# The filter's complex product on VectorE, with forward products on two column tiles and back products on two row tiles

### What does this kernel compute?

```python
def _attn_ref(x, filt_r, filt_i):          # x: 8 x 2496 x 256
    X = np.fft.rfft(x, axis=1)
    F = (filt_r + 1j * filt_i)[None, :, :]
    Y = X * F
    y = np.fft.irfft(Y, n=x.shape[1], axis=1)
    return y.astype(np.float32)
...
def reference(**kwargs):
    ...
    x = _attn_ref(...).reshape(B * S, D)
    x = _moe_ref(x=x, ...)     # 8 experts, one per token: relu(x @ w1) @ w2, times the gate
    return _moe2_ref(x=x, ...) # the same with a skip test and x added
```

### Which lines change?

The spectrum of a pair of indices moves to another layout: index 2*up in partitions 0 to 47, index 2*up+1 in partitions 64 to 111, real parts in columns 0 to 255 and imaginary parts in columns 256 to 511. The forward products become four of 64 output partitions a step, two for each half, in place of two of 96. VectorE multiplies by both tables in the new layout, then subtracts and adds, so that the complex product is complete. The back products take 64 rows each (real, then imaginary part), the two indices on two row halves and into two PSUM banks; there are four a step as before. The sign of the imaginary table, until now in the back matrices, is multiplied in once by GpSimd. The banks of stages A and D serve as every second pair of stage C's banks, with two further waits.

```diff
     mb = np.zeros((U, 2, N2, 2, N2))
-    mc = np.zeros((U, 2, 2, N2, 2, N2))
+    mc = np.zeros((U, 2, N2, 2, N2))
+    signs = np.zeros((U, N2))
...
-        mc[k1, 0] = cm
-        mc[k1, 1, 0] = sign[:, None, None] * cm[1]
-        mc[k1, 1, 1] = -sign[:, None, None] * cm[0]
-
-    mb = mb.reshape(U, 2, 2, G, PB).transpose(0, 2, 1, 3, 4).reshape(U, PB, PB).transpose(1, 0, 2)
-    mc = mc.reshape(U, 2, PB, 2, 2, G).transpose(0, 1, 2, 4, 3, 5).reshape(U, 2, PB, PB).transpose(2, 0, 1, 3)
-    f = lambda x: np.ascontiguousarray(x, dtype=np.float32)
-    return f(ma), f(mb), f(mc), f(md), rows.reshape(U, PB)
+        mc[k1] = cm
+        signs[k1] = sign
+
+    mb = mb.reshape(U, 2, 2, G, 2, N2).transpose(2, 1, 3, 0, 4, 5).reshape(PB, U, 2, N2)
+    mb = np.concatenate([mb, np.zeros((PB, U, 2, HALF - N2))], axis=3)
+    mc = mc.reshape(U, 2, N2, 2, 2, G).transpose(0, 2, 1, 4, 3, 5).reshape(U, N2, 2, PB)
+    return ma, mb, by_half(mc), md, by_half(signs), rows
+
+
+def by_half(x):
+
+    x = np.concatenate([x, np.zeros((U, HALF - N2, *x.shape[2:]), x.dtype)], axis=1)
+    return np.moveaxis(x.reshape(UP, 2, HALF, *x.shape[2:]), 0, 2).reshape(2 * HALF, UP, *x.shape[2:])
...
-        mb, mc = sb("mb", [PB, U, PB]), sb("mc", [PB, U, 2, PB])
-        fr, fi = sb("fr", [PB, U, D]), sb("fi", [PB, U, D])
+        mb, mc = sb("mb", [PB, U, 2, HALF]), sb("mc", [2 * HALF, UP, 2, PB])
+        fr, fi = sb("fr", [2 * HALF, UP + 1, D]), sb("fi", [2 * HALF, UP, D])
+        sign = sb("sign", [2 * HALF, UP])
...
-        filtered = sb("filtered", [PB, 2, 2, 2 * D])
+        scaled = sb("scaled", [2 * HALF, 2, 2, 2, D])
+        filtered = sb("filtered", [2 * HALF, 2, 2, D])
...
-        pad_ps = [ps(f"p_ad{i}", [PA, 2 * D]) for i in range(2)]
+        p_ad = ps("p_ad", [128, 2, 2 * D])
+        pad_ps = [p_ad[0:PA, i] for i in range(2)]
         p_b = [ps(f"p_b{i}", [128, 2 * D]) for i in range(2)]
-        p_c = [ps(f"p_c{i}", [PA, 2 * D]) for i in range(2)]
+        p_c2 = ps("p_c", [128, 2, 2 * D])
+        p_c = [p_c2[0:PA, i] for i in range(2)]
+
+        c_banks = [x[0:PB, :, 0:D] for x in (p_c2, p_ad)]
...
-                for to, src in ((mb, c_mb), (fr, fr_t), (fi, fi_t), (mc, c_mc)):
-                    sp.dma_start(to[:, lo:hi], src[:, lo:hi]).then_inc(tables_in[i], 16)
+                a, z = lo // 2, hi // 2
+                sp.dma_start(mb[:, lo:hi], c_mb[:, lo:hi]).then_inc(tables_in[i], 16)
+                sp.dma_start(fi[:, a:z], fi_t[:, a:z]).then_inc(tables_in[i], 16)
+                first = a + (i > 0)
+                sp.dma_start(fr[:, first:z + 1], fr_t[:, first:z + 1]).then_inc(tables_in[i], 16)
+                sp.dma_start(mc[:, a:z], c_mc[:, a:z]).then_inc(tables_in[i], 16)
...
+            for i, (lo, hi) in enumerate(U_CHUNKS):
+                at = slice(lo // 2, hi // 2)
+                pool.wait_ge(tables_in[i], 16 * 4)
+                nc.gpsimd.tensor_tensor(fi[:, at], fi[:, at], sign[:, at].unsqueeze(2).broadcast_to(
+                    [2 * HALF, (hi - lo) // 2, D]), ALU.mult).then_inc(fi_signed, 1)
...
-                    nc.scalar.activation(c_out[:, s].rearrange("p u d -> p (u d)"), p_c[up % 2][0:PB],
-                                         ACT.Copy).then_inc(c_copied, 1)
+                    nc.scalar.activation(c_out[:, s], c_banks[up % 2], ACT.Copy).then_inc(c_copied, 1)
...
+                            dve.wait_ge(fi_signed, i + 1)
                     dve.wait_ge(b_done, UP * b + up + 1)
+                    parts = p_b[up % 2][:].rearrange("p (c d) -> p c d", c=2)
+                    both = lambda x: x.broadcast_to([2 * HALF, 2, D])
+                    nc.vector.tensor_tensor(scaled[:, up % 2, 0], parts, fr[:, 0:2] if up == 0 else both(fr[:, up + 1:up + 2]),
+                                            ALU.mult)
+                    nc.vector.tensor_tensor(scaled[:, up % 2, 1], parts, both(fi[:, up:up + 1]),
+                                            ALU.mult).then_inc(b_scaled, 1)
+                    dve.wait_ge(b_scaled, UP * b + up + 1)
                     if past(b, 1) or up >= 2:
                         dve.wait_ge(c_done, UP * b + up - 1)
-                    for n, table in enumerate((fr, fi)):
-                        ins = nc.vector.tensor_tensor(filtered[:, up % 2, n], p_b[up % 2][0:PB],
-                                                      table[:, 2 * up:2 * up + 2].rearrange("p u d -> p (u d)"), ALU.mult)
-                    ins.then_inc(b_filtered, 1)
+                    nc.vector.tensor_tensor(filtered[:, up % 2, 0], scaled[:, up % 2, 0, 0], scaled[:, up % 2, 1, 1], ALU.subtract)
+                    nc.vector.tensor_tensor(filtered[:, up % 2, 1], scaled[:, up % 2, 0, 1], scaled[:, up % 2, 1, 0],
+                                            ALU.add).then_inc(b_filtered, 1)
...
+                if past(b, 1):
+                    pe.wait_ge(c_copied, UP * b - 1)
...
+                    pe.wait_ge(d_copied, GP * b)
...
-                            pe.wait_ge(b_filtered, UP * b + up - 1)
-                        for i in range(2):
-                            u = 2 * up + i
-                            mm = nc.tensor.matmul(p_b[up % 2][0:PB, i * D:(i + 1) * D], mb[:, u], b_in[:, u],
-                                                  start=True, stop=True)
+                            pe.wait_ge(b_scaled, UP * b + up - 1)
+                        for c in range(2):
+                            for i in range(2):
+                                mm = nc.tensor.matmul(p_b[up % 2][i * HALF:(i + 1) * HALF, c * D:(c + 1) * D],
+                                                      mb[:, 2 * up + i, c], b_in[:, 2 * up + i], start=True, stop=True)
                         mm.then_inc(b_done, 1)
                     if up >= 1:
                         v = up - 1
                         pe.wait_ge(b_filtered, UP * b + v + 1)
                         if v >= 2:
                             pe.wait_ge(c_copied, UP * b + v - 1)
-                        for i in range(2):
-                            for n in range(2):
-                                mm = nc.tensor.matmul(p_c[v % 2][0:PB, i * D:(i + 1) * D], mc[:, 2 * v + i, n],
-                                                      filtered[:, v % 2, n, i * D:(i + 1) * D],
-                                                      start=(n == 0), stop=(n == 1))
+                        for c in range(2):
+                            for i in range(2):
+                                at = slice(i * HALF, (i + 1) * HALF)
+                                mm = nc.tensor.matmul(c_banks[v % 2][:, i], mc[at, v, c], filtered[at, v % 2, c],
+                                                      start=(c == 0), stop=(c == 1))
                         mm.then_inc(c_done, 1)
...
-    rows = transform_matrices()[4]
+    rows = transform_matrices()[5]
+    fr, fi = by_half(inputs["filt_r"][rows[:, 0]]), by_half(inputs["filt_i"][rows[:, 0]])
+    fr = np.concatenate([fr[:, 0:1], by_half(inputs["filt_r"][rows[:, 1]])[:, 0:1], fr[:, 1:]], axis=1)
     return {
         "x_t": x,
-        "fr_t": inputs["filt_r"][rows].transpose(1, 0, 2),
-        "fi_t": inputs["filt_i"][rows].transpose(1, 0, 2),
+        "fr_t": fr, "fi_t": fi,
```

More of the change, by code:

```diff
@@ L41 @@
 PB = 2 * N2
+HALF = 64
 GP, UP = G // 2, U // 2
@@ L119, in transform_matrices @@
             rows[0, 1, 0] = N // 2
-        mc[k1, 0] = cm
-        mc[k1, 1, 0] = sign[:, None, None] * cm[1]
-        mc[k1, 1, 1] = -sign[:, None, None] * cm[0]
-    mb = mb.reshape(U, 2, 2, G, PB).transpose(0, 2, 1, 3, 4).reshape(U, PB, PB).transpose(1, 0, 2)
-    mc = mc.reshape(U, 2, PB, 2, 2, G).transpose(0, 1, 2, 4, 3, 5).reshape(U, 2, PB, PB).transpose(2, 0, 1, 3)
-    f = lambda x: np.ascontiguousarray(x, dtype=np.float32)
-    return f(ma), f(mb), f(mc), f(md), rows.reshape(U, PB)
+        mc[k1] = cm
[7 more added lines that the diff above has]
+    return np.moveaxis(x.reshape(UP, 2, HALF, *x.shape[2:]), 0, 2).reshape(2 * HALF, UP, *x.shape[2:])
 def constants():
-    ma, mb, mc, md, _ = transform_matrices()
+    ma, mb, mc, md, sign, _ = transform_matrices()
     i = np.arange(128)
@@ L143, in constants @@
     return {
-        "c_ma": ma, "c_mb": mb, "c_mc": mc, "c_md": md,
+        "c_ma": f(ma), "c_mb": f(mb), "c_mc": f(mc), "c_md": f(md), "c_sign": f(sign),
         "c_ident": f(np.eye(128)), "c_before": f(i[:, None] < i[None, :]),
@@ L242, in build @@
 def build(nc, x_t, fr_t, fi_t, w_gate, w1, w2, w_skip2, w_gate2, w12, w22,
-          c_ma, c_mb, c_mc, c_md, c_ident, c_before, c_tok, c_small, out):
+          c_ma, c_mb, c_mc, c_md, c_sign, c_ident, c_before, c_tok, c_small, out):
     region = [nc.dram_tensor(f"region{m}", [REGION, ROW], F32, kind="Internal").ap() for m in range(2)]
@@ L265, in build @@
         k["tiles"] = small[0:TABLE, 2 * E:2 * E + 1]
-        filter_stage(nc, k, x_t, fr_t, fi_t, w_gate, c_ma, c_mb, c_mc, c_md, c_ident, c_before,
```

(15 more changed lines are left out.)

### What did one profiled run look like?

One profiled execution on the slowest core, in us unless ns is written; L12 is line 12 of the kernel. 1 busy time (PEld: TensorE's weight loads), 2 busy tenths in 40 slices (PEclk: granted clock), 3 DMA queues, 4 the chain that ended last, 5 costly groups with the idle time before them and its releaser, 6 DMA issues. The chain is left out here.

```text
span 2557.3 us, 44646 instructions
## 1 busy us (share of the span) xinstructions
PE 2177.1 (85%) x13061; PEld 1835.9 (72%) x13062; DVE 1132.0 (44%) x2764; ACT 730.6 (29%) x1272; POOL 741.3 (29%) x643
## 2 busy tenths in 40 slices
PE   5999999998479999987999799996991859689786
PEld 2566666666368889887898689896991758578675
DVE  1344443344445455544555455544453424344333
ACT  1222222221133333323333233332330323222221
POOL 0032223332512333422324232332222214142311
PEclk7998998989689999998999899998995879899888
DMA  8865787666311212120121202111020222231211
GB/s 247 240 189 144 209 220 219 187 183 187 83 59 45 80 42 69 35 85 27 42 69 35 87 20 82 34 39 54 29 75 16 76 69 85 69 104 60 87 27 43
DMA packets 170975, 239.70 MB, mean 94 GB/s; under 512 B 21099, under 2 KB 141632, under 8 KB 170479
## 3 DMA queue, kind: packets, MB, share of 16 engines
q1 hardware_dynamic: 119471, 166.73, 22.8%
q0 software_dynamic: 29760, 50.81, 6.3%
q10 hardware_dynamic: 21632, 20.45, 2.8%
HBM read 137.75 MB, written 126.64 MB: 103 GB/s over the span
## 5 line engine op out<-in xcount | busy, mean ns | idle before, releaser
L1290 PE MATMUL mix_p_o<-mix_w_hi,mix_h_hi 128*128 128x256 f32 x1855 | 539.3, 291 | 28.0 <-DVE mix_h_lo L1186 23.0
L1290 PE MATMUL mix_p_o<-mix_w_lo,mix_h_hi 128*128 128x256 f32 x1832 | 519.1, 283 | 0.0
L1290 PE MATMUL mix_p_o<-mix_w_hi,mix_h_lo 128*128 128x256 f32 x1832 | 517.8, 283 | 0.0
L1039 POOL DMA_INDIRECT region<-mix_rows,mix_next_idx x168 | 168.1, 1001 | 744.2 <-DVE mix_rows L1211 636.5
L1290 PEld LDWEIGHTS mix_p_o<-mix_w_hi,mix_h_hi 128*128 128x128 f32 x1855 | 352.2, 190 | 33.9 <-DVE mix_h_lo L1186 24.8
L1266 PE MATMUL mix_p_h<-mix_x_hi,mix_w_hi 128*128 128x512 f32 (+2 forms) x504 | 215.8, 428 | 162.6 <-issue 144.9
L1290 PEld LDWEIGHTS mix_p_o<-mix_w_hi,mix_h_lo 128*128 128x128 f32 x1832 | 348.4, 190 | 2.4
L1290 PEld LDWEIGHTS mix_p_o<-mix_w_lo,mix_h_hi 128*128 128x128 f32 x1832 | 347.3, 190 | 0.0
L1043 POOL DMA_INDIRECT out<-mix_rows,mix_out_idx x252 | 250.0, 992 | 329.4 <-DVE mix_rows L1213 253.2
L442 POOL DMA_INDIRECT region<-rows,idx x192 | 192.2, 1001 | 503.3 <-issue 503.3
L1094 ACT ACTIVATE mix_h_hi<-mix_p_h 128x512 fp32r<-128x512 f32 x252 | 150.6, 597 | 507.0 <-PE mix_p_h L1266 505.6
(11 more groups left out here) (177 smaller groups left out, 3196.9 us busy)
## 6 DMA issues: line engine op xcount, KB each, us to landing
mix_xin<-region SPq DMA_DIRECT2D x65, 520.0 KB, 3.8
stage<-w SPq DMA_DIRECT2D x32, 1024.0 KB, 7.4
stage<-x_t SPq DMA_DIRECT2D x48, 416.0 KB
a_dram<-a_out SPq DMA_DIRECT2D x48, 416.0 KB
c_dram<-c_out ACTq DMA_DIRECT2D x104, 192.0 KB, 2.1
rows<-c_dram SPq DMA_DIRECT2D x48, 416.0 KB
b_in<-a_dram SPq DMA_DIRECT2D x16, 768.0 KB, 9.6
region<-zero_rows SPq DMA_DIRECT2D x16, 520.0 KB, 3.4
```

Of the source, the lines that this page charges most:

```text
L1039: pool.indirect_dma_start(out=region[1], out_offset=bass.IndirectOffsetOnAxis(ap=next_idx[:, par, n:n + 1], axis=0), in_=rows[:, par, n], ...
L1290: mm = nc.tensor.matmul(p_o[n % 2][:, 0:D], h[:, f, tok], w[:, par, at], start=(f == 0 and i == 0), stop=(f == chunks - 1 and i == len(pro ...
```

### What were the times without the change?

| what | value |
|---|---|
| median of 3 runs | 2563.32 us (2539.03 to 2579.15) |
| profiled execution | 2559.03 us, span 2557.3 us |
| TensorE matmul busy | 2177.1 us (85%) |
| VectorE busy | 1132.0 us (44%) |
| ScalarE busy | 730.6 us (29%) |
| GpSimd busy | 741.3 us (29%) |
| granted TensorE clock, mean | 0.904 of full |
| DMA moved | 239.70 MB |

### What happened to the run time?

Change in run time: +2.0%.

| | before | after |
|---|---|---|
| median | 2551.18 us of 4 runs (2532.22 to 2579.15) | 2599.53 us of 4 runs (2589.73 to 2612.86) |
| ratio, 95% interval | | 1.0204 (1.0156 to 1.0252) |
| profiled execution | 2559.03 us, span 2557.3 us | 2606.85 us, span 2604.6 us |
| TensorE matmul busy | 2177.1 us | 2129.2 us |
| VectorE busy | 1132.0 us | 1207.3 us |

The kernel became 2.0% slower, about 48 us by the medians. The ratio is taken from the fast runs alone, so it isn't quite the quotient of the medians. TensorE is busy 48 us less and VectorE 75 us more.

A forecast was written before the change was run, and what follows sets the result against it. TensorE bounds the filter before; after, VectorE bounds nine of thirteen steps. +3 to +4 us a batch, eight times, gives about +28 us, less hidden waits and smaller tables, net +20: 2583 us, range 2545 to 2660.

The forecast's parts named there:

- a change within 2% as the likeliest case: Whole kernel: time within 2% of before, chance 0.66, against 0.04 faster and 0.30 slower by over 2%.
- the 3 to 4 us that I had summed: Filter, per batch: nine VectorE steps (28 us) plus four TensorE steps (9.6 us), some 37 us against 33.7.
- five slots for four products: Filter products on halves: second pass pairs with the next product's first; 10 x 0.216 = 2.16 us, about 2.4 with tiling changes.
- The strongest rival: Filter: halves don't run at once, 3.7 us a step, +115 us, 2675 us; slower by over 2% had chance 0.30.
- The slots too many: Filter, TensorE's step: 5 slots for each four products, 2.16 us, about 2.4 us with two changes of tiling.
- the step with routing work too many: Filter: nine of a batch's thirteen steps carry routing work and become VectorE's, 28 us.
- the slightly short VectorE term: Filter, VectorE's step: multiplies, wait, add and subtract at 0.35 to 0.40 us each; about 2.0 us, 3.1 with routing work.
- +28 before the deductions: Filter, whole run: +3 to +4 us a batch, eight times, on the path, about +28 us.
- The time that I had taken off for ScalarE's copy: Filter: some of the 29.6 us in which ScalarE's copy waited for its buffer's store hides the added time.
- The mixtures are untouched: Mixtures, after the filter: the change adds no time there.

### Why was the prediction right in range and direction, and wrong about most of the cost?

I had forecast 2583 us, with 2545 to 2660 as the range, some 20 us more than before, and a change within 2% as the likeliest case. Measured: 2599.5 us against 2551.2, a ratio of 1.0204 with an interval of 1.0156 to 1.0252, which lies across the 2%. The time lies in the range; the 48 us are more than double the forecast 20, and the larger part of them comes from a place that I had called untouched. That the time fell in the range is therefore in part luck: the range was wide enough for a cost that I had left out.

**What bounds the changed steps: right.** I said that VectorE would take over from TensorE in the steps that carry routing work. I counted nine of these in a batch's thirteen; the kernel has eight, steps 0 to 2 and 4 to 8. In a batch's stages B and C TensorE's busy time fell from 34.6 to 28.1 us and VectorE's rose from 24.3 to 34.0 us, and the stretch grew from 35.2 to 38.7 us, within the 3 to 4 us that I had summed. With the subtract and the add left out, and TensorE's products as changed, the stretch took 31.0 us; so those two operations, 0.42 us each, and the wait ahead of them turn a gain of 4 us a batch into a loss of 3.5. In the step shown above VectorE took 3.27 us with routing work (forecast 3.1) and 2.05 us without (forecast 2.0). The Trainium skill, TensorEngine Tiling (Array Packing), section PSUM Bottleneck, says that tiling speeds up TensorE but not the emptying of PSUM, which may then be the limit; by that rule the trace agrees in part: VectorE is at 34.0 of 38.7 us, but the two operations that were added read SBUF.

**How the halves run: mis-sized.** I took five slots for four products, as the two passes of one product would follow each other and only the second could be paired. The trace shows four slots: passes begin in pairs 7 ns apart, pair behind pair about every 0.215 us, and eight passes end 1.08 us after the first began. That left TensorE at about 2.05 us for a step, not 2.4. The Trainium skill's same page, section Key Properties, says that different tiles can run their weight loads and matmuls in parallel; pairs 7 ns apart agree with that, though the records don't name a pass's tile. Turning the order of the products, so that neighbours in the program were on the same half, changed nothing (38.8 us for the stretch), so my reason for the pairing isn't shown. The strongest rival, halves in turn at 3.7 us a step, didn't happen. The slots too many, the step with routing work too many and the slightly short VectorE term nearly cancel, and that is luck.

**The filter's sum: about right at full clock, too large otherwise.** At full clock it is +3.5 us for each of six batches, +2.9 for the last and -6.3 for the first, about +17.5 us together, where I had +28 before the deductions and +20 net. But I had priced every batch at full clock, and three of the six middle batches of the profiled kernel before were not: with the granted clock at its lower level for a part of stages B and C they took 38.8 to 39.5 us in place of 35.2. A changed batch at a mean clock of 0.90 took 39.6 in place of 38.7, as VectorE sets its steps and not TensorE. So in the two profiled executions the stages B and C of all eight batches differ by 7.4 us only. The time that I had taken off for ScalarE's copy didn't come off: its waits for the store of its buffer sum to 29.9 us after, 29.6 before. What lowered the sum at full clock was the first batch. What made the first batch shorter, its steps of about 2.15 us without routing work in place of 2.59 or shorter waits for its smaller tables (the longest step 7.4 us in place of 13.1), wasn't separated.

**"The mixtures are untouched": the step that failed.** The main cause of the slowdown is the place of the mixtures' code in TensorE's program. The new filter has 78 more products in its three copies of stages B and C, four instructions each, and by my count 5 other instructions, so all code behind it stands 317 instructions later. The second mixture, with the same 2832 passes and the same 448 us of TensorE, then took 596.6 us in place of 570.2: +26.4 us, more than the filter's. TensorE waits ahead of tiles while blocks of program are loaded, 65 packets of 16 KB in place of 38. The kernel before, with nothing changed but 317 small instructions put between filter and mixtures (the shifted kernel below), had 65 packets and 603.0 us there. The changed kernel with 195 such instructions put in at the same place, which makes the shift 512 instructions (the realigned kernel), had 38 packets and 566.8 us; as a whole it took 2563.9 us, a ratio of 1.0069 (1.0027 to 1.0112), of which 6.7 us are the inserted instructions' own time. Of five kernels profiled, the two with 38 packets took 567 and 570 us there and the three with 65 took 597 to 603; no run lies between.

How the 48 us divide is less sure. The code's place is worth 26.4 us by the second mixture's stretch, some 20 us by the shifted kernel's runs (about 45 us less the increments' 25.5) and some 42 by the realigned kernel's (35.6 us less than the changed kernel, and 6.7 for the increments). The filter is +17.5 us at full clock, and about 11 us, with an interval from nothing to about 22, by the realigned kernel's ratio less its increments. In the two profiled executions 26.4 of the 47.3 us stand in the second mixture, 7.4 in stages B and C, and about 12.7 in stage D of the first seven batches, whose products the change leaves as they were. That stage takes some 25 us, but 35 to 40 where the granted clock falls to a mean of 0.61 to 0.72; this happened once in the kernel before, three times in the same kernel shifted, twice in the changed one and never in the changed one realigned. Whether the place of code bears on that isn't shown.

The Trainium skill, Runtime: NRT & Kernel Launch, section Instruction fetch mechanics, says that program is fetched in 16 KB blocks of 256 instructions, and that a taken branch to a target that isn't held forces a fetch before execution goes on. The trace agrees: packets of 16 KB (65 of them are 1.06 MB), and waits ahead of the first product of a tile, behind the branches that choose the tile's body. A shift of 512 instructions, two such blocks, brought the old number of packets back, and one of 317 didn't.

### What carries over to other kernels?

Before work is moved from one engine to another, add up the receiving engine's step where its other work is densest: here VectorE had 1.3 us to spare in quiet steps and 0.3 in busy ones, and two operations of 0.42 us undid a real gain on TensorE. Read such a step at both levels of the clock: a step that TensorE sets grows when its clock falls (35.2 to 39.3 us here), one that VectorE sets hardly does (38.7 to 39.6). And when code that has branches follows the changed part, compare the program loads and the issue waits behind it: a change of a few hundred instructions can move that part by more than it moves its own, and a realigned twin of the kernel tells the two apart.

### What did the runs show of the hardware that I had not expected?

- The second mixture took 567 to 570 us with 38 packets of program and 597 to 603 us with 65, in five kernels; which it was depended on TensorE's instruction count ahead of it (0 and +512 against +317), not on what the instructions do.
- Float32 products on halves of TensorE's array run with their passes in pairs: eight passes of 256 columns took 1.08 us where four on the whole array took 1.03, for 64-column halves of the output as for 64-row halves of the input (1.11 us), and in either order of issue (pairs 7 ns and 13 to 14 ns apart).
- A semaphore increment in TensorE's program costs about 0.15 us, an estimate from two waits: 317 of them made a wait of 29.7 us one of 55.2, 195 made it 36.4.
- With the clock at its lower level for a part of the stretch, at a mean of 0.87, stages B and C took 39.3 us in the kernel before and 39.7 in the changed kernel with its products in turned order; at full clock they took 35.2 and 38.8.
